# Two seams of a two-layer kernel: parts, sums and copies in other places of the queues, and one store for two

### Which function is being tuned?

```python
# q, k, v: (4, 8, 576, 64)
scores = (q @ k.T) / sqrt(64)
attn = (scores * decay_mask) @ v                # per head
x = attn as (2304, 512)

# first layer
xn = x / sqrt(mean(x * x) + 1e-6) * rms_g
y = (silu(xn @ w_gate) * (xn @ w_val)) @ w_out  # 512 -> 1536 -> 512

# second layer
h = y @ w_in                                    # 512 -> 2048
g = where(h >= 1, h, where(h <= -1, 0, (h + 1) ** 2 / 4))
out = g @ moe2_w_out                            # 2048 -> 512
```

### What was edited?

Five things are changed. In the last two steps of the first layer, `wo` and `yp` operations have other places on ScalarE and VectorE, and `S4`'s raw sum goes to another buffer (`wo21`). In the projection, `y_hi(0, T2)` stands behind the first copy, and `y_c22` of the last tile stands earlier. Ahead of the second layer, only the start of tile `NT+1` is prepared, and its rest and the tiles `NT+2` and `NT+3` are prepared within steps 0 to 2. `parabola` and `joined` of steps 1 and 2 have other places. SyncE stores each step of the second layer with one transfer of four rows of blocks in place of two transfers of two, except the last two steps.

```diff
         def wo_raw(i):
-            return wo21[:, :, :] if i in (S1, A21) else wot[i][:, 1, :, :]
+            return wo21[:, :, :] if i in (S1, A21, S4) else wot[i][:, 1, :, :]
...
+            def store_step(g):
+                sp.wait_ge(s_a, GB + 4 * (g - GB) + 4)
+                t = tile_of(g) - NT
+                f = 4 * (unit_of(g) - 2 * UB)
+                sp.dma_start(b_s[:, f:f + 4, t * SEQ:(t + 1) * SEQ].rearrange("p (q n) t -> p q n t", q=2),
+                             gathered(g).rearrange("p q n h t -> p q n (h t)")).then_inc(d_as[g % 2], 16)
...
-                if n:
+                if n == GC - 1:
                     store_b(g - 1, 0)
-                if n == GC - 1:
                     sp.wait_ge(s_p, 7 * g + 5)
                     load_b(2)
-                if n:
                     store_b(g - 1, 1)
+                elif n:
+                    store_step(g - 1)
...
@@ ScalarE, wo_hi @@
+                if i == S4:
+                    act.wait_ge(s_p, 7 * (GB - 1) + 2)
@@ ScalarE, first layer @@
+                if g == GB - 2:
+                    wo_hi(S1)
+                if g == GB - 1:
+                    y_hi(0, B11)
                 copy(g, 2)
...
-                if g == GB - 1:
-                    y_hi(0, B11)
+                if g == GB - 2:
+                    wo_hi(A12)
                 copy(g, 3)
...
-                if g == GB - 2:
-                    wo_hi(S1)
-                    wo_hi(A12)
...
@@ ScalarE, between the layers and second layer @@
-            for i in range(7):
-                tile_hi(NT + 1, i)
+            tile_hi(NT + 1, B11)
...
-            tile_hi(NT + 2, B11)
             for g in range(GB, GALL):
                 un, n = unit_of(g), g - GB
                 copy(g, 0)
                 if n == 0:
-                    tile_hi(NT + 2, T1)
-                    tile_hi(NT + 2, B21)
+                    tile_hi(NT + 1, T1)
+                if n == 2:
+                    tile_hi(NT + 3, B11)
                 if n:
                     parabola(g - 1, 0)
-                if n == 1:
-                    tile_hi(NT + 3, T2)
-                if n > 1 and n != 4:
+                if n > 2 and n != 4:
                     parabola(g - 1, 1)
                 copy(g, 1)
 
                 if n == 0:
-                    for i in (T2, B22, T3):
-                        tile_hi(NT + 2, i)
+                    for i in range(B21, T4 + 1):
+                        tile_hi(NT + 1, i)
+                if n in (1, 2):
+                    parabola(g - 1, 1)
...
@@ VectorE, wo_sum(S4) @@
-                    dve.wait_ge(s_p, 7 * (GB - 1) + 2)
+                    dve.wait_ge(s_wol, WO_LOW.index(S1) + 1)
@@ VectorE, first layer @@
+                if g == GB - 2:
+                    wo_lo(S1)
+                if g == GB - 1:
+                    y_lo(0, B11)
                 c12(g)
+                if g == GB - 2:
+                    wo_sum(S4)
...
+                if g == GB - 1:
+                    y_sum(0, T1)
+                c22_c21(g)
...
+                if g == GB - 2:
+                    wo_lo(A12)
+                    wo_lo(S2)
-                if g == GB - 1:
-                    wo_lo(S1)
-                    y_lo(0, B11)
-                    wo_sum(S4)
-                    y_sum(0, T1)
-                c22_c21(g)
...
             gated(GB - 1)
-            wo_lo(A12)
...
@@ VectorE, between the layers and second layer @@
             tile_sums(NT + 1)
-            for i in range(7):
-                token_lo(NT + 1, i)
-            tile_sums(NT + 2)
-
-            for i in (B11, T1, B21):
-                token_lo(NT + 2, i)
+            token_lo(NT + 1, B11)
+            token_lo(NT + 1, T1)
             for g in range(GB, GALL):
                 un, n = unit_of(g), g - GB
-                if n:
+                if n == 2:
+                    tile_sums(NT + 3)
+                    token_lo(NT + 3, B11)
+                    token_lo(NT + 3, T1)
+                if n == 1 or n > 2:
                     joined(g - 1, 0)
...
                 c11(g)
                 if n == 0:
-                    for i in (T2, B22, T3, T4):
-                        token_lo(NT + 2, i)
-                if n == 1:
-                    for i in (B11, T1, B21):
-                        token_lo(NT + 3, i)
+                    for i in range(B21, T4 + 1):
+                        token_lo(NT + 1, i)
...
                 c12(g)
                 if n == 0:
-                    tile_sums(NT + 3)
+                    tile_sums(NT + 2)
```

More of the change, by code:

```diff
@@ L385, in stored @@
         def stored(g):
-            return 16 * (g // 2 + 1) if g < GB else 8 * GB + 32 * ((g - GB) // 2 + 1)
+            if g < GB:
+                return 16 * (g // 2 + 1)
+            return 8 * GB + 16 * ((g - GB) // 2 + 1 + (g >= GALL - 2))
         def t_raw(T, i):
@@ L1253, in _ @@
             for t in range(NT):
-                y_hi(t, T2)
+                if t:
+                    y_hi(t, T2)
                 y_copy(t, 0)
+                if t == 0:
+                    y_hi(t, T2)
                 y_hi(t, B22)
@@ L1317, in _ @@
                 if n == 0:
-                    for i in (T2, B22, T3):
-                        tile_hi(NT + 2, i)
+                    for i in range(B21, T4 + 1):
+                        tile_hi(NT + 1, i)
+                if n in (1, 2):
+                    parabola(g - 1, 1)
                 if n == 1:
-                    tile_hi(NT + 3, B22)
-                    tile_hi(NT + 3, T3)
-                    parabola(g - 1, 1)
+                    tile_hi(NT + 2, T2)
+                    tile_hi(NT + 2, B22)
+                if n == 2:
+                    tile_hi(NT + 3, T1)
+                    tile_hi(NT + 3, B21)
                 if n == 4:
                     parabola(g - 1, 1)
-                elif n > 1:
+                elif n:
                     parabola(g - 1, 2)
+                if n == 2:
+                    tile_hi(NT + 3, T2)
+                    tile_hi(NT + 3, B22)
                 copy(g, 2)
                 if n == 0:
+                    tile_hi(NT + 2, B11)
+                if n == 1:
+                    tile_hi(NT + 2, T3)
                     tile_hi(NT + 2, T4)
-                if n == 1:
-                    tile_hi(NT + 3, T4)
-                    parabola(g - 1, 2)
                 if n == 3:
@@ L1343, in _ @@
                     plain_w_hi(1, (0,))
-                if n > 1:
+                if n:
                     parabola(g - 1, 3)
                 copy(g, 3)
-                if n == 1:
-                    parabola(g - 1, 3)
                 if n == 0:
-                    for i in (B11, T1, B21):
-                        tile_hi(NT + 3, i)
+                    tile_hi(NT + 2, T1)
+                    tile_hi(NT + 2, B21)
+                if n == 2:
+                    tile_hi(NT + 3, T3)
+                    tile_hi(NT + 3, T4)
                 if n == 3:
@@ L1760, in y_c11 @@
                 dve.wait_ge(s_yc, 4 * t + 1)
+                if t == 0:
+                    dve.wait_ge(s_wol, WO_LOW.index(S4) + 1)
                 dve.tensor_tensor(yr[t][:, 0:2, 0:HALF], pair[Y][:, :, 0:HALF], ycp[0][:, :, :], ALU.add).then_inc(s_yd, 1)
@@ L1804, in _ @@
                     wo_sum(S1)
+                if g == GB - 1:
+                    y_sum(0, T1)
+                c22_c21(g)
+                if g == 2 * UB + 5:
+                    wo_lo(A22)
                 if g == 2 * UB + 6:
-                    wo_lo(A22)
                     wo_sum(S2)
@@ L1832, in _ @@
                     y_sum(0, T2)
-                    wo_lo(S2)
+                    wo_lo(S4)
                     y_lo(t, T2)
                     y_sum(t, T4)
-                    wo_lo(S4)
                     y_lo(t, B22)
@@ L1860, in _ @@
                     y_c12(t)
+                    y_c22(t)
                     for i in (S4, S3, A22):
@@ L1863, in _ @@
                         token_lo(NT, i)
-                y_c22(t)
+                if t < NT - 1:
+                    y_c22(t)
                 y_c21(t)
             tile_sums(NT + 1)
-            for i in range(7):
-                token_lo(NT + 1, i)
-            tile_sums(NT + 2)
-            for i in (B11, T1, B21):
-                token_lo(NT + 2, i)
+            token_lo(NT + 1, B11)
+            token_lo(NT + 1, T1)
             for g in range(GB, GALL):
                 un, n = unit_of(g), g - GB
-                if n:
+                if n == 2:
+                    tile_sums(NT + 3)
+                    token_lo(NT + 3, B11)
+                    token_lo(NT + 3, T1)
+                if n == 1 or n > 2:
                     joined(g - 1, 0)
@@ L1880, in _ @@
                 if n == 0:
-                    for i in (T2, B22, T3, T4):
-                        token_lo(NT + 2, i)
-                if n == 1:
-                    for i in (B11, T1, B21):
-                        token_lo(NT + 3, i)
```

(22 more changed lines are left out.)

### Where does the old version spend its time?

The page is one execution under the profiler, slowest core; times in us unless marked ns, Lnnn a source line. Parts: engine busy times, 40 slices in busy tenths (PEclk is TensorE's granted clock), DMA queues, the critical chain, the costliest instruction groups (busy, mean ns, idle before and its releaser), DMA issues.

```text
span 876.0 us, 17847 instructions
## 1 busy us (share of the span) xinstructions
PE 854.8 (98%) x7332; PEld 831.5 (95%) x7332; DVE 662.5 (76%) x883; ACT 490.1 (56%) x736; POOL 163.6 (19%) x107
## 2 busy tenths in 40 slices
PE   8999999999999999899999979999999999999998
PEld 6888999999999999899999979999999889999998
DVE  5698965577954984898767996866676988988884
ACT  4666654555654565445334567877778954433331
POOL 1235263446764653000000000000000000000000
PEclk9999999999999999999999999999999999999999
DMA  9992233222336336252251004242436664444442
GB/s 257 258 256 82 82 97 103 97 94 91 103 103 211 103 103 212 96 163 80 83 163 42 8 1 156 110 156 108 148 132 220 198 218 139 127 121 139 127 122 72
DMA packets 109008, 113.46 MB, mean 130 GB/s; under 512 B 6784, under 2 KB 85696, under 8 KB 108928
## 3 DMA queue, kind: packets, MB, share of 16 engines
q1 hardware_dynamic: 108928, 112.33, 40.9%
HBM read 74.55 MB, written 37.75 MB: 128 GB/s over the span
## 4 chain that ended last, share of the span: by engine, by line
PE 88%; DVE 6%; issue 2%; ACT 1%; DMA 1%; SPq 1%; DVEq 0%; ACTq 0%
PE pair L794 17%; PE pair L796 16%; PE pair L795 16%; PE pair L988 5%; PE pair L990 5%; PE pair L989 5%; PE pair L884 4%; PE pair L885 4%; PE pair L886 4%; PE pair L738 2%; PE pair L959 2%; PE pair L960 2%; PE pair L958 2%; PE pair L749 2%; PE pair L686 2%
## 5 line engine op out<-in xcount | busy, mean ns | idle before, releaser
L794 PE MATMUL pair<-xc,wc 128*128 128x288 f32 x672 | 199.6, 297 | 1.0 <-ACT cp L1130 0.7
L795 PE MATMUL pair<-xc,wc 128*128 128x288 f32 x672 | 198.2, 295 | 0.0
L796 PE MATMUL pair<-xc,wc 128*128 128x288 f32 x672 | 197.6, 294 | 0.0
L1130 ACT ACTIVATE cp<-pair 128x576 f32<-128x576 f32 x160 | 103.5, 647 | 151.1 <-PE pair L796 142.7
L2001 POOL TENSOR_TENSOR wc<-wt,wc 128x512 fp32r<-128x512 f32 x78 | 124.0, 1614 | 117.5 <-ACT wc L1057 110.6
L794 PE MATMUL pair<-xc,wr 128*128 128x288 f32 x448 | 133.6, 298 | 6.6 <-ACT cp L1130 6.5
L795 PE MATMUL pair<-xc,wr 128*128 128x288 f32 x448 | 132.7, 296 | 0.0
L796 PE MATMUL pair<-xc,wr 128*128 128x288 f32 x448 | 132.3, 295 | 0.0
L794 PEld LDWEIGHTS pair<-xc,wc 128*128 128x128 f32 x672 | 125.9, 187 | 2.1 <-ACT cp L1130 1.0
L796 PEld LDWEIGHTS pair<-xc,wc 128*128 128x128 f32 x672 | 126.6, 188 | 0.0
L795 PEld LDWEIGHTS pair<-xc,wc 128*128 128x128 f32 x672 | 126.2, 188 | 0.0
(11 more groups left out here) (154 smaller groups left out, 1694.5 us busy)
## 6 DMA issues: line engine op xcount, KB each, us to landing
b_scratch<-cb SPq DMA_DIRECT2D x32, 576.0 KB, 2.9
a_scratch<-cb SPq DMA_DIRECT2D x24, 576.0 KB, 2.9
y<-a_scratch SPq DMA_DIRECT2D x16, 864.0 KB, 5.8
wt<-wB SPq DMA_DIRECT2D x72, 128.0 KB, 2.8
bt<-b_scratch SPq DMA_DIRECT2D x28, 256.0 KB, 2.8
bt<-b_scratch SPq DMA_DIRECT2D x56, 128.0 KB, 3.0
a_k<-kT SPq DMA_DIRECT2D x16, 288.0 KB, 5.5
a_q<-qT SPq DMA_DIRECT2D x16, 288.0 KB, 4.9
```

The costliest lines, as they stand in the source:

```text
L794: pe.matmul(o, wh, xh, start=FIRST[i] and j == 0, stop=False, skip_group_check=True)
L795: pe.matmul(o, wh, xl, start=False, stop=False, skip_group_check=True)
L796: mm = pe.matmul(o, wl, xh, start=False, stop=j == 1, skip_group_check=True)
L1130: act.activation(copied(g, n)[:, :, :], pair[(X, Q, X, X)[n]][:, :, 0:HALF], ACT.Copy).then_inc(s_c, 1)
```

### How fast was the old version?

| what | value |
|---|---|
| time, median of 3 runs | 878.76 us (877.32 to 885.46) |
| profiled execution, its own time | 877.77 us |
| its span | 876.0 us |
| PE busy | 854.8 us (98%) |
| DVE busy | 662.5 us (76%) |
| ACT busy | 490.1 us (56%) |
| POOL busy | 163.6 us (19%) |
| DMA moved | 113.46 MB |
| granted clock, mean | 0.996 |

### Did it help?

The kernel now needs 0.64% less time.

The changed kernel takes 874.08 us (median of 20 runs, 870.77 to 880.53) beside 880.86 us for the kernel before (20 runs): ratio 0.9936, 95% interval 0.9918 to 0.9955. It is faster by 0.6%: by the medians 6.8 us, where I had forecast 11.8. The profiled execution has a span of 872.2 us.

What follows compares the result with a forecast made beforehand. TensorE, busy 98% of the span, was taken to set the end, with 16 us at most to regain around the output projection. 878.8 - 5.5 - 6.5 = 867 us, range 862.5 to 872.

Steps and rivals of the forecast that it cites:

- first seam: Into the output projection, 350 to 390 us: 7.2 us lost; moving four wo operations a step earlier takes 5.5 back.
- ceiling: TensorE's loss against its steady matmul rate at both ends of the output projection, 7.2 and 9.0 us: 16 us.
- Second seam: Projection into second layer, 500 to 540 us: 9.0 us lost; c11 earlier, 2.5 us of waits return, 6.5 taken back.
- the way to a slower kernel: Steps 1 and 2: queued tile work delays ScalarE and VectorE at every product; 882 us; over 1% slower 0.04.
- The store: One store in place of two starts later, but its buffer's next use is a step away: 0 us.

### Why the forecast of 867 us was wrong

- **Main cause of the measured outcome.** The change closes the gap at the first seam and widens the one at the second. With the new places of the first layer's end and of the projection's first tile alone, the kernel took 868.3 us, ratio 0.9886; with the second layer's new order alone, 882.6 us, ratio 1.005. Together they give the measured 874.1 us (0.9936).
- **The ceiling was right.** By its count of matmuls TensorE lost 7.2 us at the first seam and 9.0 at the second. With the same operations of the second layer's first four steps in yet another order, the kernel took 861.5 us, 16.6 us below the 878.1 us of the kernel before that ran beside it: the forecast ceiling was 16. In its trace the second layer is 9.0 us shorter than before.
- **First seam: right in kind, and too small.** I took 5.5 us back for four wo operations of 1.75 us that leave VectorE's full stretch. The low part of T1 ended at 361.0 us, where I had forecast 361.4, and TensorE's gaps there went from 4.96 us to 0.27, the projection from 140.2 to 134.9 us. The low part of T2, which I had feared 1 us late, came in time: the profile puts the last 0.27 us down to ScalarE's copy of `ycp`. With the wo operations moved alone the gaps were 1.4 us in all, so these carry most of it. The traces show a gain of 7.7 us: 5.3 in the projection, 1.4 in a gap just ahead of it, and 1.0 at 307 us, where a sum of `wo` had held back a copy; this last I had overlooked. The medians give 9.9 us, with an interval of about 7 to 13.
- **Second seam: the step that failed.** I took 6.5 us back; it cost 4.4 us (882.63 against 878.19). The first half of the step held: c11 comes when its products do, and step 0 went from 17.4 to 11.2 us. What failed is the step behind it: that the other tile operations are only moved, and that about 2.5 us of waits come back with them. I had added up VectorE's work over three steps (53 operations, 36 us, against steps that last 11.2 us and not the 10.9 of my sum) and found room. The work does fit, as the kernel of 861.5 us shows, whose first four steps last 11.2, 11.5, 11.2 and 11.2 us; but a sum over an engine tells nothing of the order in it. Steps 1 to 3 lost 10.1 us in place of 2.5. I had named tile work between the copies as the way to a slower kernel, as a dozen waits of 1 us and at a small chance; it came as three gaps of 2.0, 4.3 and 2.8 us.
- **First reason inside it: copies behind tile work.** Between copy 1 and copy 2 of step 2 ScalarE had about 5 us of other operations, while TensorE's two products there take 3.2 us. In addition VectorE waited 2.5 us for ScalarE's high part of T1 with joined(1,0) behind it, and ScalarE 1.6 us for joined(1,0) with copy 2 behind it. With joined(1,0) and c11 put first the gap went from 4.3 to 2.5 us and the kernel took 871.5 us; with copy 2 of both steps put ahead of the tile work too, no gap in steps 1 and 2 was over 1.0 us, and it took 870.0 us. In the Trainium skill, "TensorE: Matmul & The Clock Gate", Part 1, the queues of ScalarE and VectorE are strictly first in, first out; the trace agrees: c11's products had ended at 523.1 us, and VectorE, idle until 525.07 us at the operation ahead of it, did it only at 525.74.
- **Second reason: the next weights came later.** I took tile NT+3's new place in step 2 as neutral. Its last high part releases the load of the next unit's weights; that fell from 9.6 us before step 3 to 0.2 us before it, and step 3 grew from 11.2 to 14.2 us. When copy 2 was put ahead and tile NT+3 ended later, this gap grew from 2.8 to 3.9 us; in the kernel of 861.5 us the load came 2.8 us before step 3, and there was no gap. No run moves the load alone.
- **Third reason, the smallest: the clock.** I counted the fall of the clock in the loss of before, and nothing for the new gaps. After the 4.3 us gap TensorE ran at 0.50 of its clock for 4.5 us more: 14 matmuls in 3.4 us, where full speed gives 26. The lower clock cost about 4.2 us in the first five steps after the change and 2.8 us before it, so 1.4 us of the loss are its share. The same page of the Trainium skill says that the slow clock is the default state and that activity releases it; the trace agrees, since the clock rose again only 4.5 us after TensorE had resumed.
- **The store: right at 0.** With the two stores back the kernel took 873.4 us (0.9942), the same within the intervals.

### What carries over to other kernels?

When operations are moved between queues, list for each copy or addition that TensorE waits for what stands ahead of it in its own queue, and the moment at which it is due; a free total over three steps is no proof that each deadline is met. Follow also what the last moved operation releases, here a weight load with a store behind it. A few short gaps can cost less than one long one of the same total length. In the nine profiles of this case, from 300 us on, no idle gap of TensorE of up to 1.6 us had a new stretch at half clock behind it; of fifteen gaps of 2.0 to 2.8 us eight had one, and all five of 3.4 us and more. The same gap of 2.0 us had one in three profiles and none in a fourth.

### What did the runs show that I had not expected?

The clock also falls in the first 85 us, in five of the nine profiled executions and not in the others, although the kernels' code is the same there. The profiled execution of the second seam's change alone had this stretch:

```profile
0.00:60.00 60.00, 54.02 (x956) 45.43 (x958) 34.58 (x89) 28.12 (x66) 12.80 (x13) 0.91 0.88 231
```

The kernel before, whose code is the same there, had this:

```profile
0.00:60.00 60.00, 55.85 (x1076) 46.51 (x1078) 40.00 (x100) 32.08 (x74) 14.54 (x14) 1.00 0.93 256
```

So 120 matmuls fewer in the same time, and the 24 steps ended 6 us later. The clock is at most 5 us of that (a granted clock of 0.91 over 60 us); the rest is longer waits, one of 2.1 us for which the profile shows no releaser. Spans of single profiled executions are therefore a poor measure here (886.7 us for a kernel whose median is 882.6), and the ratio of many runs or the length of the stretch in question has to be read. The kernel whose second layer has no gap (861.5 us) is also the steadiest, 860.5 to 862.6 us over six runs, and its granted clock was 1.0 over the whole span of the profiled one.
